# Counting and way products of an expert routing: from a 32-column or 32-row part of the TensorE array to all of it

## The edit

The counting products take 128 columns of weights in place of 32. For tile `g` they read columns `g*32` to `g*32 + 128` of a flat buffer in which 96 columns of zeros stand ahead of tile 0; so the wanted 32 columns are the last ones of the 128, and the counts land in rows 96 to 127 of `ps_k`. The other 96 rows of `ps_k` get sums of the three tiles ahead with this tile's `counted`, which nobody uses. The marks are made in rows 96 to 127 of `flag`, whose other rows are zero, and the way product runs over all 128 rows with the whole of `ones`. GpSimd writes the zeros, in two fills among the constants.

```diff
+FOLD = P // WAYS
...
-        above = carve(TT, WAYS, dt=BF16)
+        above_flat = carve((FOLD - 1 + TT) * WAYS, dt=BF16)
+        above = above_flat[:, (FOLD - 1) * WAYS:].rearrange("p (g w) -> p g w", w=WAYS)
+        ways_at = slice(P - WAYS, P)
...
                 nc.gpsimd.memset(ones, 1.0).then_inc(route_consts, 1)
+                nc.gpsimd.memset(above_flat[:, 0:(FOLD - 1) * WAYS], 0.0).then_inc(route_consts, 1)
+                nc.gpsimd.memset(flag, 0.0).then_inc(route_consts, 1)
...
             def flag_full(p, n):
                 dve.wait_ge(counts_done, p * ROUNDS + n + 1)
-                ts(is_full[0:WAYS], ps_k[0:WAYS, 0:EXPERTS], CAP - 0.5, None, ALU.is_ge, ALU.max,
-                   accum_out=flag[0:WAYS, 0:1]).then_inc(flag_ready, 1)
+                ts(is_full[ways_at], ps_k[ways_at, 0:EXPERTS], CAP - 0.5, None, ALU.is_ge, ALU.max,
+                   accum_out=flag[ways_at, 0:1]).then_inc(flag_ready, 1)
...
-                    last = nc.tensor.matmul(ps_k[0:WAYS, 0:EXPERTS], above[:, g, :], counted[:, :, g],
+                    last = nc.tensor.matmul(ps_k[:, 0:EXPERTS], above_flat[:, g * WAYS:g * WAYS + P], counted[:, :, g],
                                             start=g == 0, stop=g == TT - 1)
...
             def count_ways(p, n):
                 pe.wait_ge(flag_ready, p * ROUNDS + n + 1)
-                nc.tensor.matmul(ps_k[:, 8:9], ones[0:WAYS, :], flag[0:WAYS, 0:1], start=True, stop=True)\
+                nc.tensor.matmul(ps_k[:, 8:9], ones, flag[:, 0:1], start=True, stop=True)\
                     .then_inc(ways_done, 1)
```

More of the change, by code:

```diff
@@ L728, in route_constants @@
                 nc.gpsimd.memset(ones, 1.0).then_inc(route_consts, 1)
+                nc.gpsimd.memset(above_flat[:, 0:(FOLD - 1) * WAYS], 0.0).then_inc(route_consts, 1)
+                nc.gpsimd.memset(flag, 0.0).then_inc(route_consts, 1)
                 nc.gpsimd.memset(restart_tile, 1.0).then_inc(route_consts, 1)
-                pool.wait_ge(route_consts, 8)
+                pool.wait_ge(route_consts, 10)
                 nc.gpsimd.memset(restart_tile[:, :, 0:1], 0.0).then_inc(route_consts, 1)
@@ L735, in route_constants @@
                 nc.gpsimd.memset(minus_ones, -1.0).then_inc(route_consts, 1)
-                pool.wait_ge(route_consts, 11)
+                pool.wait_ge(route_consts, 13)
                 nc.gpsimd.affine_select(out=minus_earlier, in_=minus_ones, compare_op=ALU.is_gt, fill=0.0,
@@ L1170, in largest @@
                 nc.vector.memset(keyed[:, EXPERTS, :], 0.5)
-                dve.wait_ge(route_consts, 12)
+                dve.wait_ge(route_consts, 14)
                 nc.vector.tensor_copy(prefer_open, prefer)
@@ L1551, in permute @@
                 last.then_inc(perm_done, 1)
-            pe.wait_ge(route_consts, 12)
+            pe.wait_ge(route_consts, 14)
             for what, *a in down_order():
```

## The program it belongs to

```python
cap = N // E                                   # 3072 // 8 = 384
logits = x @ w_gate
order = np.argsort(-logits.flatten())
for idx in order:
    tok, e = (int(idx) // E, int(idx) % E)
    if assigned[tok] >= 0 or counts[e] >= cap:
        continue
    assigned[tok] = e
    counts[e] += 1
for e in range(E):
    mask = assigned == e
    out[mask] = np.maximum(x[mask] @ w1[e], 0.0) @ w2[e]
```

## Where the time went without the edit

| | before |
|---|---|
| median of 3 runs | 916.34 us |
| span of the profiled execution, first to last instruction | 914.4 us |
| mean granted TensorE clock, share of full speed | 0.973 |
| TensorE (PE) busy | 854.2 us, 93% |
| VectorE (DVE) busy | 489.5 us, 54% |
| ScalarE (ACT) busy | 373.1 us, 41% |
| GpSimd (POOL) busy | 228.9 us, 25% |
| TensorE's share of the chain that ended last | 77% |
| counting products' share of that chain (L1519) | 3% |

### Profiler output for the unedited kernel

One profiled execution on the slowest core, in us unless ns is written; L12 is line 12 of the kernel. 1 busy time (PEld: TensorE's weight loads), 2 busy tenths in 40 slices (PEclk: granted clock), 3 DMA queues, 4 the chain that ended last, 5 costly groups with the idle time before them and its releaser, 6 DMA issues.

```text
span 914.4 us, 16641 instructions
## 1 busy us (share of the span) xinstructions
PE 854.2 (93%) x6297; PEld 751.4 (82%) x6297; DVE 489.5 (54%) x1270; ACT 373.1 (41%) x826; POOL 228.9 (25%) x227
## 2 busy tenths in 40 slices
PE   5879999989999999999999999999877999999994
PEld 4667787867777778888888888888877999999994
DVE  9265667565666654546677877877612222222120
ACT  5364545454545543433323333323223444444431
POOL 5800000000000000120000000000014677777741
PEclk9979999999999999999999999999997999999998
DMA  7843444443444334554444544433502555455510
GB/s 215 231 124 114 123 135 134 129 150 110 142 134 121 119 104 144 201 191 125 153 136 125 155 129 117 129 102 116 163 29 85 156 173 153 157 165 179 168 49 26
DMA packets 59735, 123.68 MB, mean 135 GB/s; under 512 B 8336, under 2 KB 37008, under 8 KB 59664
## 3 DMA queue, kind: packets, MB, share of 16 engines
q1 hardware_dynamic: 44496, 75.23, 29.0%
q0 software_dynamic: 10560, 42.48, 12.9%
q10 hardware_dynamic: 4608, 5.02, 2.0%
HBM read 83.37 MB, written 34.60 MB: 129 GB/s over the span
## 4 chain that ended last, share of the span: by engine, by line
PE 77%; DVE 10%; DMA 3%; ACT 3%; ACTq 3%; issue 2%; POOL 1%; SPq 1%; DVEq 0%; POOLq 0%
PE ps_h L1401 14%; PE ps_h L1403 11%; PE ps_h L1402 11%; PE ps_heads L1346 4%; PE ps_heads L1401 4%; PE ps_heads L1403 3%; PE ps_heads L1402 3%; ACTq L851 3%; PE ps_k L1519 3%; PE ps_gate L1401 2%; PE ps_u L1401 2%; PE ps_gate L1450 2%; PE ps_gate L1403 2%; PE ps_gate L1402 2%; PE ps_u L1403 2%
## 5 line engine op out<-in xcount | busy, mean ns | idle before, releaser
L1401 PE MATMUL ps_h<-x_hi,w_hi 128*128 128x384 f32 x576 | 208.0, 361 | 10.5 <-DVE x_lo L1068 8.9
L1402 PE MATMUL ps_h<-x_lo,w_hi 128*128 128x384 f32 x576 | 195.4, 339 | 0.0
L1403 PE MATMUL ps_h<-x_hi,w_lo 128*128 128x384 f32 x576 | 195.2, 339 | 0.0
L1401 PEld LDWEIGHTS ps_h<-x_hi,w_hi 128*128 128x128 f32 x576 | 109.5, 190 | 43.8 <-issue 27.3
L899 ACT ACTIVATE g_hi<-qk 128x384 fp32r<-128x384 f32 x128 | 67.1, 525 | 175.1 <-PE ps_h L1403 94.2
L1073 DVE TENSOR_TENSOR w_raw<-ps_h,w_raw 128x384 f32<-128x384 f32 x128 | 71.1, 556 | 125.2 <-ACT w_raw L870 124.8
L704 POOL DMA_DIRECT2D g_kept<-w_raw x64 | 34.7, 543 | 335.3 <-DVE w_raw L1073 335.3
L1402 PEld LDWEIGHTS ps_h<-x_lo,w_hi 128*128 128x128 f32 x576 | 110.0, 191 | 0.0
L1403 PEld LDWEIGHTS ps_h<-x_hi,w_lo 128*128 128x128 f32 x576 | 109.9, 191 | 0.0
L870 ACT ACTIVATE w_raw<-ps_h 128x384 f32<-128x384 f32 x128 | 62.5, 488 | 115.6 <-PE ps_h L1403 115.5
L754 POOL TENSOR_TENSOR w_lo<-w_raw,w_hi 128x1536 fp32r<-128x1536 f32 x28 | 97.9, 3512 | 40.8 <-ACT w_hi L943 40.6
(11 more groups left out here) (207 smaller groups left out, 1672.4 us busy)
## 6 DMA issues: line engine op xcount, KB each, us to landing
g_kept<-w_raw POOLq DMA_DIRECT2D x64, 384.0 KB, 2.9
qk<-g_kept SPq DMA_DIRECT2D x64, 384.0 KB, 3.3
w_raw<-w SPq DMA_DIRECT2D x32, 768.0 KB, 4.4
qk<-qkf SPq DMA_DIRECT2D x64, 144.0 KB, 3.0
vals<-v SPq DMA_DIRECT2D x32, 144.0 KB, 3.9
x_rows<-cum_rel POOLq DMA_DIRECT2D x24, 192.0 KB, 4.2
qk<-qkf SPq DMA_DIRECT2D x60, 72.0 KB, 2.4
xT<-y_pair ACTq DMA_DIRECT2D x48, 72.0 KB, 3.4
```

The source lines that it names most:

```text
L1401: nc.tensor.matmul(to, a_hi, b_hi, start=start, stop=False)
L1402: nc.tensor.matmul(to, a_hi, b_lo, start=False, stop=False)
L1403: last = nc.tensor.matmul(to, a_lo, b_hi, start=False, stop=stop)
```

## Timing with the edit

New time over old: 0.9918, so faster.

The changed kernel takes 907.09 us (median of 4 runs, 904.36 to 909.74) against 916.17 us before (4 runs, 912.52 to 918.31). The ratio is 0.9918, with a 95% interval of 0.9892 to 0.9945: 0.8% faster, and the interval leaves out 1. Four later runs of the same kernel gave 907.20 us at a ratio of 0.9915 (0.9889 to 0.9940). The quotient of the two medians is 0.9901; the ratio with its interval is the one on record, formed from fast runs alone.

The account below looks back on a forecast made before the run. TensorE, busy 48 to 49 of every 50 us, was taken to bound the stage. Savings of 0.17 us (count) and 0.17 us (way product) over 35 rounds gave 12 us, less 3 us: 9 us, so 907.3 us, range 903.8 to 911.8.

Parts of the forecast that it names:

- The mechanism: Around partial products in the routing search TensorE's array seems to drain; next weights aren't loaded under the running product.
- The size of one round: In each of 35 search rounds, 0.17 us saved at the counting products and 0.17 us at the way product.
- What does not arrive: 3 us taken off the 12 us, for 7 first rounds and some rounds beside the expert weights.
- 13 counting bursts: In the search, 13 counting bursts wait for VectorE's last compare; way products behind them also hang on VectorE.
- the choosing between passes: The choosing starts from TensorE's progress and was to shift along; no size of its own given.
- entry drain: Drain on entering the counting products; none left to save at 13 bursts that wait for VectorE's last compare.
- The way to the other side: 128-column weights slow 840 counting products, 0.045 instead of 0.027 us: adds 15 us, near 922 us; slower by over 0.3%: 0.03.

## Afterwards

### Why the prediction was right, and what it left out

The prediction was 907.3 us in a range of 903.8 to 911.8; 907.09 us was measured, 9.1 us less than before by the medians and 7.5 us by the ratio. The main cause is this: in each of the 35 rounds of the search, 24 counting products and later one way product stand between float32 products that fill the array. As long as they used 32 columns or 32 rows, the float32 products on either side were 0.19 us (counting) and 0.18 us (way product) further apart than with the whole array.

- **The mechanism was right.** The prediction said that TensorE drains around products that use a part of the array, so that the next weights are not loaded under the running product. Inserted alone between full products, a small product of the whole array made the way from one float32 product to the third behind it 0.65 us long, one of 32 or 64 columns or rows 0.83 to 0.84 us, and two narrow ones in a row 0.85 us. So the cost is 0.18 us for each change of shape and back, half at each, and hardly depends on what is done in between. At each change the next weight load comes about 0.1 us late. "TensorEngine Tiling (Array Packing)" of the Trainium skill, under Tiling Modes, says that changing the tiling mode drains TensorE; the traces agree as far as a stop at each change goes, with 0.18 us for both ways, and do not show whether the array is empty.
- **The size of one round was a little low.** Forecast were 0.17 us for the count and 0.17 us for the way product; measured were 0.19 (1.45 to 1.26 us) and 0.18 us (0.83 to 0.65 us). Over 35 rounds that is 13 us instead of 12. With only the counts widened the search became 4.6 us shorter, with only the way products 5.7 us, with both 10.2 us (half-clock stretches taken off in each). The 0.03 us from one counting product to the next was kept.
- **What does not arrive was right in size, and its reason only in part.** Forecast were 3 us; 35 * 0.37 = 13.0 us less the 10.2 us that arrived are 2.8 us. The prediction said that 13 counting bursts wait for VectorE. That number counts weight loads beside products: 6 counting bursts waited, and in a seventh only the weight load, each the first of a pass. About 1.7 us were lost in the 7 first rounds, where the way product now waits for VectorE's marks: in five passes it starts 1.49 us behind its count, which was 1.45 before and is 1.27 in the later rounds, and in the fourth and fifth pass that way grew from 2.04 to 2.17 and from 1.82 to 1.96 us. About 0.6 us were lost because the choosing between passes did not shift along wholly. The six ways from a pass's last product, which ranks the tokens, to the next pass's first count grew by 0.01, 0.01, 0.11, 0.27 (8.41 to 8.68), 0.11 and 0.12 us. The last part, about 0.6 us, is what the prediction called an entry drain that isn't left to save: the way product at the end of a pass is followed by the ranking product, which always used the whole array, so that way shrank by 0.11 us (2.84 to 2.73) where others shrank by 0.20, and the count behind it waits for VectorE anyway. The three parts are rounded and come to 2.9 us. That 3 us fitted although the number of waiting bursts was misread is luck in part.
- **TensorE's clock was left out.** The prediction had no term for it. In the changed kernel's first trace the granted clock fell from 2.4 to 1.2 GHz behind TensorE's waits in the fourth and fifth pass, and twice the way from a way product to the next count took 4.30 us instead of 2.73: 3.1 us in all. A second trace had this once. Of two traces of the kernel before one had it once and the other never; with only the counts or only the way products widened it came once each, and with the small products inserted in each round it never came. Whether the change makes it more frequent is open; that it costs 1.4 to 1.6 us each time is shown. With VectorE relieved of most of 14 operations around these passes the waits shrank and the clock stayed full inside the search in the one trace taken, which does not show that the waits cause the fall. Behind the search, the stretch to the end is 1.2 and 0.9 us longer in the two traces of the changed kernel than in the first of the kernel before (283.1 and 282.8 us against 281.9). In both kernels TensorE waits 3.79 us for VectorE there, until 650.0 us before and until 642.4 us in the first trace of the changed kernel. The clock was at half from 651 to 654 us before, but from 641 to 648 us in the changed kernel. No experiment went into that.
- **The way to the other side did not come.** The prediction's strongest rival priced 128-column weights at 0.045 us a product. Their loads take 96 ns in the median and those of 32 columns 95 ns, and 24 products take 0.80 us from first start to last end in both. "TensorE: Matmul & The Clock Gate" of the Trainium skill, under LDWEIGHTS, puts a load at its number of columns over 1.2 ns. As an estimate by that, 128 columns would take about 107 ns and 32 columns about 27 ns; these traces do not agree for bfloat16, and the measurement decides.

That the forecast meets the median this closely is in part luck: it had 1 us too little gain, 0.2 us too much that does not arrive, and nothing for a clock that took 1.4 to 3.1 us inside the search. The noise is of the same size: from the first counting product to the last ranking product the gain is 7.1 us in the first pair of traces (200.9 to 193.8) and 10.4 us in the second (202.5 to 192.1).

### What to carry to other kernels

Look at what stands around a small product in TensorE's queue, not at its own duration: if it uses 32 or 64 rows or columns between full-array float32 products, it costs about 0.18 us more than one padded with zeros or with columns that nobody reads. Between other products this wasn't measured. Padding cost nothing here, where 24 counting products took 0.80 us with 32 columns and with 128. Group partial products of one shape, since the second one costs 0.02 us. Then ask which engine the freed time runs into: here about a fifth of it did not arrive, most of that where VectorE's work was already nearly the last to finish. And when a view gives waits by line, see whether it counts weight loads beside products: 13 waits were 6 here.

### What the runs showed of the hardware

- A product of 64 columns or 64 rows holds TensorE up as a product of 32 does: 0.84 and 0.83 us against 0.83 us, and 0.65 us for the whole array.
- The stop comes at both changes of shape: entering a product of 32 columns takes 0.09 us longer than entering one of the whole array (0.44 against 0.35 us), and leaving it 0.09 us longer (0.39 against 0.30).
- Rows 96 to 127 serve as well as rows 0 to 31: past the way product it is 0.83 us from float32 product to float32 product in either.
- Waits of 1.2 us ahead of a count and 0.3 us ahead of its way product were followed by half clock in one trace of the kernel before and not in the other, with the same waits to 0.01 us.
- The attention stage is the same in every kernel, and still the first counting product behind it started between 424.2 and 431.6 us in eight traces. A difference of half a per cent between kernels is better read from the bounds of the stage that was changed than from the medians.
